# Fused attention and two gated MLPs: a place in SBUF for each third of the tokens, attention's steps in one row, operand sums and normalisation earlier in their queues

**Profiler page.** How to read it: one execution, slowest core, us unless ns; L and a number is a source line. 1 busy time by engine, 2 the same in 40 slices (tenths; PEclk the granted TensorE clock), 3 DMA queues, 4 the chain that set the end, 5 groups by cost and what they waited for, 6 DMA issues and landing times.

```text
span 954.1 us, 15522 instructions
## 1 busy us (share of the span) xinstructions
PE 904.3 (95%) x5336; PEld 808.0 (85%) x5336; DVE 567.8 (60%) x1286; ACT 467.6 (49%) x1023; POOL 621.3 (65%) x503
## 2 busy tenths in 40 slices
PE   6999989999998899899999998999989999999998
PEld 4666778898887799887898887888979999998998
DVE  5565646665566456856556657556665555576554
ACT  6666474465545443366554554635426344335330
POOL 4468487657672976838766663685765977755940
PEclk9999999999999999999999999999989999999999
DMA  7553422122211212232223212211123222122201
GB/s 239 161 167 125 137 84 105 41 96 75 83 64 41 91 67 78 77 115 65 93 85 101 71 57 79 86 52 45 46 81 109 76 67 67 67 67 65 69 23 66
DMA packets 46141, 80.76 MB, mean 85 GB/s; under 512 B 4208, under 2 KB 27376, under 8 KB 46064
## 3 DMA queue, kind: packets, MB, share of 16 engines
q1 hardware_dynamic: 45648, 79.32, 25.3%
q10 hardware_dynamic: 416, 0.46, 0.1%
HBM read 72.94 MB, written 6.82 MB: 84 GB/s over the span
## 4 chain that ended last, share of the span: by engine, by line
PE 78%; DVE 8%; issue 6%; POOL 5%; ACT 2%; DMA 1%; SPq 0%; DVEq 0%; ACTq 0%; POOLq 0%
PE quad_ps L582 13%; PE quad_ps L584 12%; PE quad_ps L583 12%; PE o_ps L582 10%; PE o_ps L584 9%; PE o_ps L583 9%; PE attn_ps L636 5%; PE attn_ps L604 2%; PE attn_ps L619 2%; PE quad_ps L619 2%; PE quad_ps L604 2%; POOL wo_lo L1234 2%; DVE xs_lo L973 1%; POOL wq_lo L1221 1%; DVE h_lo L1020 1%
## 5 line engine op out<-in xcount | busy, mean ns | idle before, releaser
L582 PE MATMUL quad_ps<-xs_hi,wq_hi 128*128 128x384 f32 x840 | 295.7, 352 | 3.6 <-DVE xs_lo L973 1.3
L584 PE MATMUL quad_ps<-xs_hi,wq_lo 128*128 128x384 f32 x840 | 283.6, 338 | 0.0
L583 PE MATMUL quad_ps<-xs_lo,wq_hi 128*128 128x384 f32 x840 | 283.4, 337 | 0.0
L1184 POOL TENSOR_TENSOR soft<-soft,recip 128x512 f32<-128x512 f32 (+2 forms) x80 | 72.9, 911 | 169.7 <-DVE recip L933 169.6
L582 PE MATMUL o_ps<-h_hi,wo_hi 128*128 128x384 f32 x480 | 169.5, 353 | 11.0 <-DVE xf L1031 9.2
L582 PEld LDWEIGHTS quad_ps<-xs_hi,wq_hi 128*128 128x128 f32 x840 | 159.3, 190 | 23.4 <-issue 15.9
L1221 POOL TENSOR_TENSOR wq_lo<-raw_q,wq_hi 128x768 fp32r<-128x768 f32 x60 | 110.5, 1842 | 86.8 <-ACT wq_hi L791 86.8
L583 PE MATMUL o_ps<-h_lo,wo_hi 128*128 128x384 f32 x480 | 163.1, 340 | 0.0
L584 PE MATMUL o_ps<-h_hi,wo_lo 128*128 128x384 f32 x480 | 162.9, 339 | 0.0
L583 PEld LDWEIGHTS quad_ps<-xs_lo,wq_hi 128*128 128x128 f32 x840 | 159.6, 190 | 0.0
L584 PEld LDWEIGHTS quad_ps<-xs_hi,wq_lo 128*128 128x128 f32 x840 | 159.2, 189 | 0.0
(11 more groups left out here) (62 smaller groups left out, 1399.5 us busy)
## 6 DMA issues: line engine op xcount, KB each, us to landing
raw_q<-w SPq DMA_DIRECT2D x24, 512.0 KB, 3.6
raw_q<-w_gate SPq DMA_DIRECT2D x18, 512.0 KB, 3.5
raw_q<-w_val SPq DMA_DIRECT2D x18, 512.0 KB, 4.6
wo_lo_raw<-w_out SPq DMA_DIRECT2D x18, 512.0 KB, 3.6
wo_lo_raw<-w_times_wout SPq DMA_DIRECT2D x12, 512.0 KB, 3.7
w_raw<-w3t SPq DMA_DIRECT2D x16, 256.0 KB, 3.1
outT<-xf SPq DMA_DIRECT2D x8, 384.0 KB, 3.6
q_sb<-qT SPq DMA_DIRECT2D x15, 192.0 KB, 3.9
```

What stands on the lines that cost most here:

```text
L582: pe.matmul(out, lh, rh, start=start, stop=False, skip_group_check=onto)
L583: pe.matmul(out, lh, rl, start=False, stop=False, skip_group_check=onto)
L584: return pe.matmul(out, ll, rh, start=False, stop=stop, skip_group_check=onto)
L1184: nc.gpsimd.tensor_tensor(out=cols, in0=cols, in1=recip[0:rows, 2 * buf:2 * buf + 2].unsqueeze(2).to_broadcast([rows, 2, keys.stop - keys. ...
```

**Starting point.**

- time, median of 3: 956.35 us (954.66 to 957.21)
- profiled execution: 955.99 us, span 954.1 us
- TensorE busy, matmuls: 904.3 us (95%)
- VectorE / ScalarE / GpSimd busy: 567.8 / 467.6 / 621.3 us
- mean granted clock of TensorE: 0.987
- DMA: 80.76 MB, mean 85 GB/s

**Computes.**

```python
def _attn_ref(q, k, v):            # q, k, v: (4, 8, 576, 64)
    scores = scale * np.matmul(q, k.transpose(0, 1, 3, 2))
    bias = slopes[:, None, None] * (-np.abs(rel))[None]        # rel = query - key
    mask = (rel >= 0) & (rel < 128)
    scores = np.where(mask, scores + bias[None], -1000000000.0)
    scores = scores - np.max(scores, axis=-1, keepdims=True)
    attn = np.exp(scores)
    attn = attn / (np.sum(attn, axis=-1, keepdims=True) + 1e-09)
    return np.matmul(attn, v)

def _moe_ref(x, w_gate, w_val, w_out):      # 2304 x 512, d_ff 1536
    return (1.0 / (1.0 + np.exp(-(x @ w_gate)))) * (x @ w_val) @ w_out

def _moe2_ref(x, w1, w2, w3, w_out):        # 2304 x 512, d_ff 1024
    a = x @ w1
    b = x @ w2
    h = a * b @ w3
    return h @ w_out

x = attn_out.transpose(0, 2, 1, 3).reshape(2304, 512)
return _moe2_ref(_moe_ref(x, ...), ...)
```

**Modification.** xf is split in three tensors, one for each third, so the third third no longer takes the place of the first. To make room, q_sb, k_sb and v_sb go from three places to two, and the staging tensors of the head's fold share the place of the third xf. The 52 attention steps behind the head go in sections 0 to 51, one each, where they stood in sections 0 to 23 and 30 to 57. At the end of a pass the sums of x blocks for P5, P7 and P6 are made in the gate and val sections of the last group, and their low parts come in the pair sections. In the first gate section of the second MLP the score stands ahead of x_lo of P2 and P3. On GpSimd the normalisation stands ahead of out_lo and the weight sums in the gate section of a second group, and behind the sums in that of a first group, which wait now for the low part of P3. In the head, the first operands and weights are prepared in other slots.

```diff
 def step_at(sec):
 
-    t = sec // PASS_SECTIONS + 1
-    n = STEPS_TO[t] + sec % PASS_SECTIONS if sec >= 0 and t < NPASS else NSTEP
-    return n if t < NPASS and n < STEPS_TO[t + 1] else None
+    return HEAD + sec if 0 <= sec < NSTEP - HEAD else None
...
 def set_of(j):
 
-    return j % 3
+    return j % 2
...
-        xf = sb(ctx, "xf", [P, KB * 2 * TP], F32)
+
+        xf = [sb(ctx, f"xf{t}", [P, KB * TP], F32) for t in range(2)]
+        with ExitStack() as early:
+            w3_raw = [sb(early, f"w3_raw{k}", [P, IB * P // 2], F32) for k in range(3)]
+            fold_sb = sb(early, "fold_sb", [P, DM], F32)
+        xf.append(sb(ctx, "xf2", [P, KB * TP], F32))
...
-        q_sb = [sb(ctx, f"q_sb{b}", [P, QC], F32) for b in range(3)]
-        k_sb = [sb(ctx, f"k_sb{b}", [P, KC], F32) for b in range(3)]
-        v_sb = [sb(ctx, f"v_sb{b}", [P, KC], F32) for b in range(3)]
+        q_sb = [sb(ctx, f"q_sb{b}", [P, QC], F32) for b in range(2)]
+        k_sb = [sb(ctx, f"k_sb{b}", [P, KC], F32) for b in range(2)]
+        v_sb = [sb(ctx, f"v_sb{b}", [P, KC], F32) for b in range(2)]
...
-                for j in range(HEAD_JOBS + 2, len(JOBS)):
-                    if sec == section_of(j - 2):
+                for j in range(HEAD_JOBS + 1, len(JOBS)):
+                    if sec == section_of(j - 1):
                         load_k(j)
                         load_q(j)
-                    if sec == section_of(j - 2) + 1:
+                    if sec == section_of(j - 1) + 1:
                         load_v(j)
...
                 act.wait_ge(pv_done, n + 1)
-                if n >= STEPS_TO[2] and n in UNIT_FIRST:
-                    act.wait_ge(out_stored[unit_of(n) % HP], 16)
...
                     if more and g % GP == GP - 1:
-                        for j in (P1, P5, P3, P2, P6):
+                        for j in (P1, P5, P2, P3, P6, P7):
                             x_hi(inst, j)
...
                 if kind == "gate":
+                    if n is not None:
+                        score(n)
                     if g % GP == G1:
                         x_lo(inst - 1, P2)
+                        x_sum(inst - 1, P4)
                         x_lo(inst - 1, P3)
-                    if n is not None:
-                        score(n)
...
                     if more and g % GP == GP - 1:
                         x_sum(inst, P5)
+                        x_sum(inst, P7)
...
                     result_21(2 * g + 1)
+                    if more and g % GP == GP - 1:
+                        x_sum(inst, P6)
...
-                    add_up(e, 0)
-                    add_up(e, 1)
-                    if more and g % GP == GP - 1:
-                        x_lo(inst, P5)
-                        x_sum(inst, P6)
-                    add_up(e, 2)
-                    add_up(e, 3)
+                    for k in range(4):
+                        add_up(e, k)
...
                     if more:
-                        x_sum(inst, P7)
-                        x_lo(inst, P6)
+                        x_lo(inst, P5)
                     add_up(e, 4)
                     if more:
-                        x_lo(inst, P7)
+                        x_lo(inst, P6)
                     add_up(e, 5)
                     if more:
                         x_sum(inst, P4)
                     add_up(e, 6)
                     add_up(e, 7)
+                    if more:
+                        x_lo(inst, P7)
...
                 if kind == "gate":
                     if first_of(g):
+
+                        pool.wait_ge(xs_split[P3], inst)
                         weight_sums(g + 1, 0)
+                        if n is not None:
+                            normalise(n)
                     elif first_of(g - 1):
                         plain_lo(g, 1)
                         sums_lo(g, 1)
+                        if n is not None:
+                            normalise(n)
                         out_lo(g - 1)
+                        weight_sums(g + 1, 0)
                     else:
                         sums_lo(g, 1)
-                    if more and not first_of(g):
-                        weight_sums(g + 1, 0)
-                    if n is not None:
-                        normalise(n)
+                        if more:
+                            weight_sums(g + 1, 0)
+                        if n is not None:
+                            normalise(n)
```

More of the change, by code:

```diff
@@ L134 @@
         PROJECTS.append((g_ - 1,))
-PASS_SECTIONS = len(SECTIONS) // NPASS
 def project_of(g):
@@ L148, in step_at @@
 def step_at(sec):
-    t = sec // PASS_SECTIONS + 1
-    n = STEPS_TO[t] + sec % PASS_SECTIONS if sec >= 0 and t < NPASS else NSTEP
-    return n if t < NPASS and n < STEPS_TO[t + 1] else None
+    return HEAD + sec if 0 <= sec < NSTEP - HEAD else None
 def section_of(j):
-    t = JOBS[j][0]
-    return (t - 1) * PASS_SECTIONS + FIRST[j] - STEPS_TO[t]
+    return FIRST[j] - HEAD
 def set_of(j):
-    return j % 3
+    return j % 2
 def before(j):
@@ L282, in build @@
         with ExitStack() as one:
-            fold_sb = sb(one, "fold_sb", [P, DM], F32)
             wo2_hi = sb(one, "wo2_hi", [P, IB * DM], F32R)
@@ L287, in build @@
             w3_lo = [sb(one, f"w3_lo{k}", [P, IB * P // 2], F32R) for k in range(4)]
-            w3_raw = [sb(one, f"w3_raw{k}", [P, IB * P // 2], F32) for k in range(3)]
         h_hi = [sb(ctx, f"h_hi{b}", [P, 4 * TH], F32R) for b in range(2)]
@@ L357, in out_cols @@
             third, hp, b, q0, _ = JOBS[j]
-            start = hp * 2 * TP + third % 2 * TP + b * S + q0 + i * P - third * TP
-            return xf[:, start:start + rows_of(n)]
+            start = hp * TP + b * S + q0 + i * P - third * TP
+            return xf[third][:, start:start + rows_of(n)]
         def w3_cols(hf):
@@ L365, in b_block @@
         def b_block(inst, kk, c):
-            tok = inst // 2 % 2 * TP + c * TH
-            return xf[:, :].rearrange("p (k t) -> p k t", k=KB)[:, 2 * kk:2 * kk + 2, tok:tok + TH]
+            whole = xf[inst // 2][:, :].rearrange("p (k t) -> p k t", k=KB)
+            return whole[:, 2 * kk:2 * kk + 2, c * TH:(c + 1) * TH]
         def pair_of(ap):
@@ L393, in piece, with acc_at @@
             return slice(PLACE[blk] * TH, (PLACE[blk] + 1) * TH)
-        def acc_cols(e, k):
+        def acc_at(e, k):
             c, o = O_TILES[k]
-            start = o * 2 * TP + PROJECTS[e][0] // GP % 2 * TP + c * TH
-            return slice(start, start + TH)
+            start = o * TP + c * TH
+            return xf[PROJECTS[e][0] // GP][:, start:start + TH]
         O_TILES = [(1, 0), (1, 1), (0, 0), (0, 1), (1, 2), (1, 3), (0, 2), (0, 3)]
@@ L498, in store_part @@
                 sp.wait_ge(acc_done, last + 1 + max(k for k, (_, part) in enumerate(O_TILES) if part == o))
-                start = o * 2 * TP + p % 2 * TP
-                sp.dma_start(out_v[:, o, p * TP:(p + 1) * TP], xf[:, start:start + TP]).then_inc(out_stored[o], 16)
+                sp.dma_start(out_v[:, o, p * TP:(p + 1) * TP], xf[p][:, o * TP:(o + 1) * TP]).then_inc(out_stored[o], 16)
             load_k(0)
@@ L514, in _ @@
             load_wo2(5)
-            load_k(2)
-            load_q(2)
             load_wo2(6)
@@ L520, in _ @@
             load_v(1)
-            load_v(2)
             load_bias(1)
             for s in range(SLOTS + 1):
-                for j in range(3, HEAD_JOBS + 2):
-                    if s == FIRST[j - 2]:
+                for j in range(2, HEAD_JOBS + 1):
+                    if s == FIRST[j - 1]:
                         load_k(j)
                         load_q(j)
-                    if s == FIRST[j - 2] + LAG_PV:
+                    if s == FIRST[j - 1] + LAG_PV:
                         load_v(j)
@@ L571, in _ @@
                 start = (NPASS - 1) * TP + c * TH
-                sp.dma_start(out_v[:, o, start:start + TH], xf[:, acc_cols(len(PROJECTS) - 1, k)]
+                sp.dma_start(out_v[:, o, start:start + TH], acc_at(len(PROJECTS) - 1, k)
                              ).then_inc(out_stored[o], 16)
@@ L593, in scores @@
                 if n >= HEAD:
-                    drained = n in STEPS_TO
+                    drained = n == HEAD
                     pe.wait_ge(pt_done, n if drained else n - 1)
@@ L614, in turn @@
                 else:
-                    wait(pe, scored, n + 1 if n + 1 in STEPS_TO else n + 2)
+                    wait(pe, scored, min(n + 2, NSTEP))
                 for c in chunks_of(n):
@@ L843, in _ @@
                     nc.scalar.copy(w3_hi[hf % 4][:, :], w3_raw[hf % 3][:, :]).then_inc(w3_hi_done, 1)
+                if s == 19:
+                    x_hi(0, P1)
                 if s == 20:
-                    x_hi(0, P1)
-                if s == 22:
                     x_hi(0, P5)
-                if s == 21:
+                if s == 23:
                     weights_hi(0, 0)
-                if s == 26:
+                if s == 28:
                     weights_hi(0, 1)
```

(31 more changed lines are left out.)

**Outcome.** Change in run time: -3.1%.

The changed kernel takes 927.54 us (926.85 to 927.88), against 956.78 us for the kernel before on the same chip: a ratio of 0.9689, with a 95% interval of 0.9656 to 0.9721. It is about 29 us faster; 943 us was forecast, and the range ended at 935.

What follows compares the result with a forecast made beforehand. TensorE was taken to set the time, busy 904.3 of 954.1 us, with at most 50 us idle to gain. Gains of 20 us less 7 given back: 956.35 - 20 + 7 = 943 us, 8 times in 10 between 935 and 953.

Steps and rivals of the forecast that it cites:

- the term for the late normalisation: Second groups after weight changes: multiplying soft ahead of wo_lo and weight sums comes about 5.2 us earlier, gaining 8 of 9.0 us.
- 2 us for the clock: Matmuls after a stop take 0.32 us, elsewhere 0.19; fewer stops should return 2 us more.
- The late score: Two x_lo subtractions of 0.9 us each stand ahead of the score on VectorE; moving them behind gains 5 of 6.3 us.
- operand sums made ahead: Pass end: a 2.55 us sum ahead of the accumulation TensorE waits for moves to earlier sections, gaining 5 of 9.0 us.
- the new wait on GpSimd: GpSimd newly waits for VectorE's x_lo of P3; no size of its own, part of the 7 us given back.
- the give-back: 7 us for six attention steps through the first pass end, two places for q, k, v, and GpSimd's new wait.
- A second reading: End of a pass: x_lo of P5 takes the place of the moved operand sum, so 5 of 9.0 us are gained.
- The rival, late loads: With two places loads start late; 1.3 us stops at 20 jobs behind the head cost 26 us: 962 us; slower 0.08.

**Why the prediction was right in its direction and too small.**

**The main cause.** The kernel took 927.54 us where 943 was forecast with a range from 935 to 953. It got about 29 us faster, chiefly because GpSimd now multiplies soft (the exponentials of a step's scores) by the reciprocals of their sums ahead of the low part of w_out and the weight sums. With this order put back alone the changed kernel took 947.98 us, not 927.54; the kernel before with this order alone took 940.92 us, not some 957 to 959. So it is worth 16 to 20 us of the 29. TensorE's sections that held these stops shrank by 18.1 us in all.

**Where the sum failed: the term for the late normalisation, 8 us, with 2 us for the clock.** It was sized from three waits of 9.0 us in all, read from 230 us of the span on. Two things were left out. A fourth stop of 3.4 us lay at about 140 us, outside the stretch that was looked at: the waits from 107 us to the end hold 12.4 us of it in the kernel before. And a stop was priced at its idle time: the sections of TensorE's work (42 large matmuls each) with stops of 3.4, 3.8 and 3.3 us were longer by 5.2, 5.5 and 5.1 us than sections without one (9.38 us). The rest, 1.7 to 1.8 us each, is the clock. So late normalisation cost 12.4 us of stops and some 5.3 us of clock, where the sum had 8 us, and 2 us for the clock behind stops of every kind. Behind a stop the large matmuls followed each other at 0.32 us and later at 0.18, the two levels being 1.2 and 2.4 GHz. The trace of before has five stretches of such slow matmuls behind the head, 49 in all, behind the three longest stops for soft and behind both stops at the pass ends; the changed kernel has none, and behind the head TensorE's busy time fell by 8.4 us (809.0 to 800.6) for the same 4742 matmuls. With the late normalisation put back alone, 7.3 us of busy time returned. I had seen the 0.32 us and had given 2 us for it.

The Trainium skill (TensorE: Matmul & The Clock Gate, section What's actually happening) says that a TensorE which has been idle runs at 1.2 GHz and comes back to 2.4 once it is busy again. The traces agree: 0.32 and 0.18 us. They show as well that the length of a stop does not tell its price alone: one stop of 3.1 us was followed by matmuls of 0.18 us in the kernel before, and by fifteen of 0.32 us when the normalisation alone was moved. Why is not shown.

**The late score, forecast 5 us, was about right.** It was to move ahead of two subtractions on VectorE. The three first gate sections of the second MLP lost 5.0 us together, 4.3 of them in the two that have an attention step; with the old order and the old place of one operand sum (P4) put back, 3.8 us returned (931.36 us).

**The pass ends: two terms wrong that partly cancel.** The forecast took 5 us for operand sums made ahead and gave back 7 us for attention's steps in one row, for two places each for q, k and v and for the new wait on GpSimd, a net loss of 2 us; measured was a net gain of about 4. With the sums put back alone the kernel took 937.95 us, so the sums are worth 10.4 us in the row without a break, twice the term. With the steps' old break too it took 931.4 us, so with the old sums the row costs about 6 us. That this is near the 7 us of the give-back is partly luck: those 7 us were also meant for the places and the wait, and the cost comes from steps and old sums meeting, which the forecast did not reckon with. The step of the reasoning that failed is that the sums were valued in the kernel before, where no attention step ran in the two pair sections at the end of a pass and the stops there were 3.4 and 4.5 us. In the new row the old sums stop TensorE four times at the first pass end, for 7.9 us in all, and for 3.4 us at the second. The two parts have to be priced together: 931.4 to 927.54 is 3.9 us gained. A second reading failed here: the forecast had a subtraction (x_lo of P5) take the place of the sum that moved away. But that subtraction already stood ahead of the same accumulation in the kernel before, and the 4.5 us stop is the two together (1.96 and 2.55 us). The change takes both away from there; the subtraction's new place is in the next section, and no stop for the accumulation is left at the second pass end.

What makes these operations dear at the pass end is, by the traces, GpSimd beside them; no run took GpSimd's work away. In the kernel before, VectorE's and GpSimd's operations around 700 us (start us, us):

```profile
698.23 1.96 DVE L973 TENSOR_TENSOR xs_lo<-xt,xs_hi 128x768 fp32r<-128x768 f32 x1 [4.01 <-ACT xs_hi L785]
700.12 2.55 DVE L967 TENSOR_TENSOR xt<-xf,xt 128x768 f32<-128x768 f32 x1
702.59 1.01 DVE L1031 TENSOR_TENSOR xf<-o_ps,xf 128x384 f32<-128x384 f32 x2
```

```profile
697.54 6.81 POOL L1192 TENSOR_TENSOR xs_lo<-xf,xs_hi 128x768 fp32r<-128x768 f32 x3 [0.83 <-ACT xs_hi L785]
```

The sum takes 2.55 us while GpSimd subtracts from 697.54 to 704.35 us, and the same sum takes 0.95 us in the changed kernel with its place in the last val section, where GpSimd stands idle for nearly all of it. In the trace of the kernel before, all 22 of VectorE's sums and subtractions of this size and kind that ran while GpSimd did nothing took 0.94 to 0.96 us; the 34 that ran beside a GpSimd operation took 0.96 to 2.84 us behind the head, and up to 4.29 us in it. The Trainium skill (SBUF — State Buffer, section SBUF: two separate sides) says that a VectorE operation with both inputs in SBUF and a GpSimd operation that reads SBUF hold a pair of ports by turns, each for its whole instruction. The trace agrees, and also in that the accumulations with one input in PSUM, in the row of two above, take about 0.5 us each there, as elsewhere (0.53 to 0.56 us for all 144).

**The rival, late loads.** Two places for q, k and v were feared to cost 1.3 us at each job. Undisturbed sections took 9.38 us before and after, and behind the head of the changed kernel TensorE waits for no load. In the head there is one new wait for a k load, 1.2 us. The cost that was feared does not show.

**What stays open.** The head was 2.6 us shorter in this profile, but the same new head took between 103.6 and 107.0 us in six profiles, so no part of the gain is put down to its new order. No run undid the two places for q, k and v or GpSimd's new wait alone, so what they cost, beyond the missing waits for loads, is not measured.

**What to carry to other kernels.**

Price a stop of TensorE by comparing the section that holds it with a like section without one, not by its idle time, and count the stops over the whole span. Put the short operation on which TensorE waits ahead of long ones with slack in its engine's queue; getting it ahead of only part of them may give all there is. Two parts of a change that meet in the same sections have to be priced together, and by a run with each alone.

**What the runs showed of the hardware.**

In the kernel before and in the changed kernel with the late normalisation put back, the seven stops of 3.0 to 3.8 us for soft were followed by 6 to 11 large matmuls at 0.32 us. Elsewhere the length of a stop tells less. A stop of 2.65 us at the first pass end was followed by 8 slow matmuls and one of 2.94 us in the same run by none (the changed kernel with the old sums); one of 2.75 us by 11 and one of 2.80 us by none (with the score put back); one of 3.4 us by 10 in the kernel before and another of 3.4 us by 16 with the old sums. Five stops of 0.9 us or less, and one of 1.9 us, were followed by none. A stop of 3.1 us was followed by none in the kernel before and by 15 when its normalisation alone was moved; the granted clock of that stretch was 0.53 over the 6 us from 288 us on:

```profile
288.00:294.00 6.00, 6.00 (x22) 5.83 (x20) 2.65 (x5) 2.35 (x7) 0.54 (x1) 0.53 0.01 3
```

Here TensorE is busy without a gap (6.00 of 6.00 us) and does 22 matmuls, where the changed kernel does 40 in the same 6 us at full clock.
